# Banded attention branch placed first, and the last pair of a rational network taken in two halves

### Which function is being tuned?

```python
# attention: batch 4, 8 heads, 768 positions, head size 64; n_global = 8, n_local = 96
keep = is_global | is_local
scores = scale * q @ k.T - slopes * dist
a = softmax(where(keep, scores, -1e9));  attn = a @ v

# mixture of experts: 3072 tokens, width 512, 8 experts, hidden 1024, one expert per token
idx = argmax(x @ w_gate);  gate = max(softmax(x @ w_gate))
out[t] = gate[t] * relu(x[t] @ w1[idx[t]]) @ w2[idx[t]]

# rational network: 3072 x 512 -> 2048 -> 512
h = x @ w_in
P = a[0] + a[1]*h + a[2]*h**2 + a[3]*h**3
Q = 1 + |b[0]|*|h| + |b[1]|*h**2
g = P / (Q + 1e-6)
y = g @ w_out
```

### Which lines change?

In the four engines that branch, the test is turned round, so that the banded version stands directly behind the branch and the general one behind it. In the last group, the last pair goes through ScalarE's and VectorE's steps as two halves of one bank each; TensorE signals after the first half of the up product, and its last down product waits for the second half only before its second block. All other pairs go as before.

```diff
-            with dve.If(banded(dve) < 1):
+            with dve.If(banded(dve) > 0):
+                dve_steps()
+            with dve.Else():
...
-            with dve.Else():
-                dve_steps()
```

The same is done for SyncE, ScalarE and TensorE. The two halves:

```diff
+            def at(g, p, half):
+                if half is None:
+                    return p % 2, g * PAIRS + p, slice(0, 2)
+                return p % 2, g * PAIRS + p + half, slice(half, half + 1)
...
             def group(g, last, again):      # ScalarE
                 for p in range(PAIRS):
+                    if last and p == PAIRS - 1:
+                        hidden(g, p, 0)
+                        g_high(g, p - 1)
+                        linear(g, p, 0)
+                        recip(g, p, 0)
+                        hidden(g, p, 1)
+                        linear(g, p, 1)
+                        recip(g, p, 1)
+                        g_high(g, p, 0)
+                        g_high(g, p, 1)
+                        continue
...
             def group(g, last, again):      # VectorE
                 for p in range(PAIRS):
+                    if last and p == PAIRS - 1:
+                        denominator(g, p, 0)
+                        g_low(g, p - 1)
+                        numerator(g, p, 0)
+                        refine(g, p, 0)
+                        quotient(g, p, 0)
+                        denominator(g, p, 1)
+                        numerator(g, p, 1)
+                        refine(g, p, 1)
+                        quotient(g, p, 1)
+                        g_low(g, p, 0)
+                        g_low(g, p, 1)
+                        continue
...
             def up(g, p, halves=False):     # TensorE
...
+                    if halves and i == 0:
+                        mm.then_inc(h2_ps, 1)
                 mm.then_inc(h2_ps, 1)
...
             def down(g, p, again, halves=False):
...
+                        if halves and (i, j) == (1, 0):
+                            pe.wait_ge(g_lo, n + 2)
```

More of the change, by code:

```diff
@@ L350, in load_batch_full @@
                     sp.dma_start(vraw[:, i, :].rearrange("p (h d) -> p h d", h=H), tiled(v, b, i)).then_inc(v_in[i], 16)
-            with sp.If(banded(sp) < 1):
+            with sp.If(banded(sp) > 0):
+                with sp.Fori(1, B) as b:
+                    load_batch(b, True)
+            with sp.Else():
                 with sp.Fori(1, B) as b:
                     load_batch_full(b)
-            with sp.Else():
-                with sp.Fori(1, B) as b:
-                    load_batch(b, True)
             def load_x(t, r, first=False):
@@ L661, in act_full @@
                     evac_o(b, i)
-            with act.If(banded(act) < 1):
+            with act.If(banded(act) > 0):
+                act_steps()
+            with act.Else():
                 with act.Fori(0, B) as b:
                     act_full(b)
-            with act.Else():
-                act_steps()
             def moe_h(t):
@@ L719, in _, with hidden @@
             act.wait_ge(coef_ready, 1)
-            def hidden(g, p):
-                r, n = p % 2, g * PAIRS + p
+            def at(g, p, half):
+                if half is None:
+                    return p % 2, g * PAIRS + p, slice(0, 2)
+                return p % 2, g * PAIRS + p + half, slice(half, half + 1)
+            def hidden(g, p, half=None):
+                r, n, k = at(g, p, half)
                 act.wait_ge(h2_ps, n + 1)
                 if p >= 2 or later(g):
-                    act.wait_ge(g_lo, n - 1)
+                    act.wait_ge(g_lo, g * PAIRS + p - 1)
@@ L728, in hidden @@
                 elif p == 1:
                     act.wait_ge(y_out, 32 * MT)
[L730 to L734, removed]
+                act.activation(quot[r][:, k, :], pair_ps[r][:, k, :], ACT.Abs, scale=coef[:, 4:5])
+                act.activation(rec[r][:, k, :], pair_ps[r][:, k, :], ACT.Square).then_inc(sq_ready, 1)
@@ L735, in linear @@
+            def linear(g, p, half=None):
+                r, n, k = at(g, p, half)
                 if p >= 1 or later(g):
[L737 to L742, removed]
+                    act.wait_ge(g_full, g * PAIRS + p)
+                act.activation(poly[:, k, :], pair_ps[r][:, k, :], ACT.Identity, scale=coef[:, 3:4],
+                               bias=coef[:, 2:3]).then_inc(lin_ready, 1)
@@ L743, in recip @@
+            def recip(g, p, half=None):
+                r, n, k = at(g, p, half)
                 act.wait_ge(den_ready, n + 1)
-                act.activation(rec[r][:, :, :], quot[r][:, :, :], ACT.Ln, bias=coef[:, 6:7]).then_inc(ln_step, 1)
+                act.activation(rec[r][:, k, :], quot[r][:, k, :], ACT.Ln, bias=coef[:, 6:7]).then_inc(ln_step, 1)
                 act.wait_ge(ln_step, n + 1)
-                act.activation(rec[r][:, :, :], rec[r][:, :, :], ACT.Exp, scale=-1.0).then_inc(rec_ready, 1)
@@ L748, in g_high @@
-            def g_high(g, p):
-                r, n = p % 2, g * PAIRS + p
+                act.activation(rec[r][:, k, :], rec[r][:, k, :], ACT.Exp, scale=-1.0).then_inc(rec_ready, 1)
+            def g_high(g, p, half=None):
+                r, n, k = at(g, p, half)
                 act.wait_ge(g_full, n + 1)
@@ L755, in g_high @@
                     act.wait_ge(g_used, g * (PAIRS - 1) + max(p - 1, 0))
-                act.activation(gh[:, r, :, :], quot[r][:, :, :], ACT.Copy).then_inc(g_hi, 1)
+                act.activation(gh[:, r, k, :], quot[r][:, k, :], ACT.Copy).then_inc(g_hi, 1)
             def outputs(g):
@@ L767, in group @@
                 for p in range(PAIRS):
-                    turning = p == PAIRS - 1 and not last
+                    if last and p == PAIRS - 1:
[9 more added lines that the diff above has]
+                        continue
                     hidden(g, p)
@@ L773, in group @@
                     recip(g, p)
-                    if turning:
+                    if p == PAIRS - 1:
                         x2_high(g + 1, 0, pair_ps[0])
                         x2_high(g + 1, 1, pair_ps[1])
+                        g_high(g, p)
                     if not last and p == 3:
                         gate_exp(g + 1)
-                    if p == PAIRS - 1:
-                        g_high(g, p)
                     if p == 0 and again:
@@ L948, in pe_full @@
                         route_rank(b, i // 2, True)
-            with pe.If(banded(pe) < 1):
+            with pe.If(banded(pe) > 0):
+                pe_steps()
+            with pe.Else():
                 with pe.Fori(0, B) as b:
                     pe_full(b)
-            with pe.Else():
-                pe_steps()
             pe.wait_ge(x_ready, NT)
@@ L1051, in _, with up @@
             moe_down(MT - 1, off_last, e_last)
-            def up(g, p):
+            def up(g, p, halves=False):
                 n = g * PAIRS + p
@@ L1065, in up, with down @@
                                    j == 0, j == KB - 1)
+                    if halves and i == 0:
+                        mm.then_inc(h2_ps, 1)
                 mm.then_inc(h2_ps, 1)
-            def down(g, p, again):
+            def down(g, p, again, halves=False):
                 n = g * PAIRS + p
@@ L1094, in group @@
                         down(g - 1, PAIRS - 2, again)
-                    up(g, p)
+                    up(g, p, last and p == PAIRS - 1)
                     if p == 0 and again:
@@ L1111, in _ @@
             down(NG - 1, PAIRS - 2, True)
-            down(NG - 1, PAIRS - 1, True)
+            down(NG - 1, PAIRS - 1, True, True)
         @block.vector
@@ L1495, in _, with at, denominator @@
             CE = 1.0 + 1e-6
-            def denominator(g, p):
-                r, n = p % 2, g * PAIRS + p
+            def at(g, p, half):
+                if half is None:
+                    return p % 2, g * PAIRS + p, slice(0, 2)
+                return p % 2, g * PAIRS + p + half, slice(half, half + 1)
+            def denominator(g, p, half=None):
+                r, n, k = at(g, p, half)
                 dve.wait_ge(sq_ready, n + 1)
-                dve.scalar_tensor_tensor(out=quot[r][:, :, :], in0=rec[r][:, :, :], scalar=coef[:, 5:6],
-                                         in1=quot[r][:, :, :], op0=ALU.mult, op1=ALU.add).then_inc(den_ready, 1)
@@ L1503, in numerator @@
-            def numerator(g, p):
-                r, n = p % 2, g * PAIRS + p
+                dve.scalar_tensor_tensor(out=quot[r][:, k, :], in0=rec[r][:, k, :], scalar=coef[:, 5:6],
+                                         in1=quot[r][:, k, :], op0=ALU.mult, op1=ALU.add).then_inc(den_ready, 1)
+            def numerator(g, p, half=None):
+                r, n, k = at(g, p, half)
                 dve.wait_ge(lin_ready, n + 1)
-                dve.tensor_tensor(poly[:, :, :], pair_ps[r], poly[:, :, :], ALU.mult).then_inc(horner, 1)
+                dve.tensor_tensor(poly[:, k, :], pair_ps[r][:, k, :], poly[:, k, :], ALU.mult).then_inc(horner, 1)
@@ L1507, in numerator @@
                 dve.wait_ge(horner, n + 1)
```

(18 more changed lines are left out.)

### Where does the old version spend its time?

The page is one execution under the profiler, slowest core; times in us unless marked ns, Lnnn a source line. Parts: engine busy times, 40 slices in busy tenths (PEclk is TensorE's granted clock), DMA queues, the critical chain, the costliest instruction groups (busy, mean ns, idle before and its releaser), DMA issues.

```text
span 1187.1 us, 19291 instructions
## 1 busy us (share of the span) xinstructions
PE 1126.0 (95%) x6205; PEld 926.8 (78%) x6206; DVE 701.1 (59%) x1358; ACT 585.4 (49%) x1049; POOL 257.5 (22%) x189
## 2 busy tenths in 40 slices
PE   3999899869999999999998999999999999999996
PEld 2777777748888888888887887888888888888885
DVE  4788788731111111111125996886896896886874
ACT  3777677512222222222234675655655655655652
POOL 1111111144436637627340001000000100100101
PEclk9999999979999999999999999999999999999998
DMA  8987662166557848848563001001001001000000
GB/s 184 306 204 193 185 167 64 47 229 225 168 204 259 271 162 292 284 147 271 182 234 126 1 1 46 27 1 45 27 0 45 27 0 45 27 0 9 27 1 35
DMA packets 138137, 141.46 MB, mean 119 GB/s; under 512 B 100448, under 2 KB 100448, under 8 KB 137056
## 3 DMA queue, kind: packets, MB, share of 16 engines
q0 software_dynamic: 27584, 92.48, 22.3%
q1 hardware_dynamic: 110496, 48.26, 15.3%
HBM read 117.65 MB, written 23.32 MB: 119 GB/s over the span
## 4 chain that ended last, share of the span: by engine, by line
PE 79%; DVE 12%; ACT 3%; issue 3%; DMA 2%; POOL 0%; SPq 0%; POOLq 0%; DVEq 0%; ACTq 0%
PE bank L977 21%; PE bank L979 21%; PE bank L978 21%; PE bank L861 3%; PE bank L824 3%; PE bank L837 2%; PE bank L1008 2%; PE bank L805 2%; DVE poly L1508 1%; PE bank L881 1%; DVE gl L1530 1%; DVE poly L1506 1%; PE bank L972 1%; DMA routed_x<-xt,slot_now 1%; DVE prob L1189 1%
## 5 line engine op out<-in xcount | busy, mean ns | idle before, releaser
L447 POOL TENSOR_TENSOR w_lo<-stage,w_hi 128x2048 fp32r<-128x2048 f32 x32 | 147.4, 4607 | 58.0 <-DMA w_hi<-in_moe_w_dram 26.2
L977 PE MATMUL bank<-w_hi,gh 128*128 128x512 f32 x384 | 151.1, 393 | 2.4 <-DVE gl L1530 2.4
L977 PE MATMUL bank<-x2Th,w_hi 128*128 128x512 f32 x384 | 149.6, 390 | 1.4 <-ACT ybuf L684 0.9
L979 PE MATMUL bank<-w_hi,gl 128*128 128x512 f32 x384 | 150.2, 391 | 0.0
L978 PE MATMUL bank<-w_lo,gh 128*128 128x512 f32 x384 | 150.2, 391 | 0.0
L979 PE MATMUL bank<-x2Th,w_lo 128*128 128x512 f32 x384 | 149.4, 389 | 0.0
L978 PE MATMUL bank<-x2Tl,w_hi 128*128 128x512 f32 x384 | 149.4, 389 | 0.0
L564 POOL DMA_INDIRECT out_dram<-stage,ids x24 | 28.5, 1188 | 523.1 <-ACT stage L764 505.5
L1421 DVE TENSOR_TENSOR hTl<-bank,hTh 128x512 fp32r<-128x512 f32 x62 | 40.0, 686 | 152.2 <-ACT hTh L689 152.2
L1415 DVE TENSOR_TENSOR xTl<-bank,xTh 128x512 fp32r<-128x512 f32 x31 | 21.4, 692 | 158.9 <-ACT xTh L677 158.9
L673 ACT ACTIVATE hbuf<-bank 128x512 f32<-128x512 f32 x62 | 37.1, 599 | 132.8 <-PE bank L979 132.8
(11 more groups left out here) (202 smaller groups left out, 2315.4 us busy)
## 6 DMA issues: line engine op xcount, KB each, us to landing
w_hi<-in_moe_w_dram POOLq DMA_DIRECT2D x32, 1024.0 KB, 6.1
stage<-in_moe_w_dram POOLq DMA_DIRECT2D x32, 1024.0 KB, 8.2
xg<-routed_x SPq DMA_DIRECT2D x31, 256.0 KB, 2.8
routed_y<-ybuf SPq DMA_DIRECT2D x31, 256.0 KB, 5.4
x<-routed_y SPq DMA_DIRECT2D x6, 1056.0 KB, 5.2
kraw<-in_k_dram SPq DMA_DIRECT2D x24, 256.0 KB, 4.2
qraw<-in_q_dram SPq DMA_DIRECT2D x24, 256.0 KB, 4.5
vraw<-in_v_dram SPq DMA_DIRECT2D x24, 256.0 KB, 4.1
```

The costliest lines, as they stand in the source:

```text
L447: pool.tensor_tensor(w_lo[:, at:at + CH], stage[:, c % 2, :], w_hi[:, at:at + CH].bitcast(F32), ALU.subtract).then_inc(chunk_ready, 1)
L977: pe.matmul(dst, lhs_hi, rhs_hi, start=first, stop=False)
L979: return pe.matmul(dst, lhs_lo, rhs_hi, start=False, stop=last)
```

### What were the times without the change?

| | |
|---|---|
| median of 3 runs | 1191.56 us |
| profiled execution, its time | 1188.75 us |
| profiled execution, its span | 1187.1 us |
| TensorE matmul busy | 1126.0 us (95%) |
| VectorE busy | 701.1 us (59%) |
| ScalarE busy | 585.4 us (49%) |
| chain that ended last | PE 79%, DVE 12%, ACT 3%, issue 3%, DMA 2% |

### What did the forecast say?

TensorE was taken to bound both ends only where it idles, with VectorE setting the pace at the end. The end's 4 us plus the start's 1.7 took 1191.56 us to 1185.9 us, range 1182.5 to 1189.3.

### Faster or slower?

New time over old: 0.9937, so faster.

The changed kernel took 1184.62 us (median of 4 runs, 1183.48 to 1185.60) against 1192.11 us (4 runs) for the kernel before in the same runs: ratio 0.9937, 95% interval 0.9920 to 0.9955. That is 7.5 us less; 5.7 us less were forecast, and the range of 1182.5 to 1189.3 us holds it. The profiled execution took 1183.48 us with a span of 1181.9 us, 5.2 us under the profiled one before.

What follows compares the result with a forecast made beforehand.

Steps and rivals of the forecast that it cites:

- Halves close the pause at the end: Kernel's end: VectorE starts the first half at once, ends near 1170.6 us, TensorE's 2.08 us pause nearly closes; about 2 us.
- The 2 us of slow matmuls: Last down product: about nine of 24 matmuls at 0.43 us instead of 0.23; clock stays up, some 2 us saved.
- The jump at the start: Kernel's start: of 4.57 us in issue before VectorE's first step, the register load stays, the jump goes; 1.5 to 2 us.
- The jump at the end is hidden: Attention's end: the new jump falls in idle time, TensorE's 10.03 us for a DMA and VectorE's 6.02 us; no cost.
- The gain of the start is carried through the attention: Start to attention: the 1.5 to 2 us saved for VectorE, ScalarE and TensorE at once is kept through the attention.
- The sum: Whole kernel: 4 us at the end plus 1.7 at the start, 5.7 us off 1191.56, giving 1185.9 us.

### Why was the prediction right, and where its sizes were off?

**The main cause.** Two parts make the 7.5 us, about equal: the halves close a pause of 2.1 us of TensorE at the end, with the slow matmuls behind it, and the banded version directly behind the branch spares the start a jump over the long general version, which cost 4.4 us there. With the last pair in halves alone the kernel took 1188.14 us, 4.3 us less (interval 2.7 to 5.8). With the banded version first alone it took 1187.5 us, 3.6 us less (1.9 to 5.1).

**Halves close the pause at the end: right.** The forecast had VectorE finish the half-size steps just as TensorE runs out of earlier work, so that the 2.08 us pause and the slow matmuls behind it go, 4 us in all. In the changed kernel the last low part ends at 1169.1 us while TensorE, which took up the last down product at 1168.8 us with the first half, is still in one unbroken row of matmuls. With the changed kernel's lead of 1.26 us added, that is 1170.4 us on the clock of the kernel before; the forecast said 1170.6. In the two profiled executions the end gains 4.0 us: the lead over the kernel before is 1.26 us at the end of the stores of the last group but one and 5.27 us at the last store.

**The 2 us of slow matmuls: right in those two traces, not always there.** From the end of the stores of the last group but one to the start of the last store, the six profiled kernels took:

| last pair | branch | time, us | clock behind the pause |
|---|---|---|---|
| whole | kernel before | 77.49 | 1.2 GHz for a while |
| whole | banded first, general left out | 77.40 | 1.2 GHz for a while |
| whole | banded first | 75.91 | 2.4 GHz |
| whole | banded second, general left out | 75.87 | 2.4 GHz |
| halves | kernel before | 73.49 | no pause |
| halves | banded first (the change) | 73.48 | no pause |

All four with a whole pair have the pause of 2.1 us. Behind it the granted clock of the kernel before, and that of the branch order alone (start:end and length in us; busy us of TensorE's matmuls and weight loads, VectorE, ScalarE and GpSimd; the granted clock as a share of 2.4 GHz; DMA share; GB/s):

```profile
1174.00:1176.00 2.00, 2.00 (x7) 1.54 (x6) 0.00 (x0) 0.60 (x1) 0.00 (x0) 0.50 0.00 0
```

```profile
1172.00:1174.00 2.00, 2.00 (x10) 1.63 (x9) 0.00 (x0) 0.60 (x1) 0.00 (x0) 1.00 0.00 0
```

So the halves are worth 2.4 us where the clock stays up, and 1.6 us more where it would have fallen; the forecast had 2 and 2, and took the second for certain.

**The jump at the start: right in kind, too small.** The forecast gave the far jump 1.5 to 2 of the 4.57 us of issue and left the rest to the register load. Measured, VectorE's first step moved from 11.62 to 7.12 us, 4.5 us, and its wait in issue from 5.70 to 1.17 us: the load, compare and branch together take at most 1.2 us, and all the rest was the jump. In the chain the register load ends ahead of the 4.57 us, and is no part of them. With the general version cut to one semaphore increment the same jump is taken and the first step comes at 7.22 us. So the cost lies in how far the target is. The DMA records say what is done in that time: in the first 14 us the kernel before moves these instruction packets (queue, kind: packets, MB, share of 16 engines), four of the five between 8 and 11 us, and the changed kernel none:

```profile
q14 instruction: 4, 0.03, 0.7%
q8 instruction: 1, 0.02, 0.5%
```

From this order in time, and from the short jump's having no such packets, the engine waits for code to be fetched from memory. The Trainium skill, page "Runtime: NRT & Kernel Launch", section "Instruction fetch mechanics", says it: code is streamed ahead in sequence, and "Branching breaks sequential prefetch", a taken branch to code outside what is held having to wait for a DMA fetch. This trace agrees with that rule; the page gives no time for it, and here it is 4.4 us. The Trainium skill, page "Advanced Engine Details and Errata", section "Control Flow Timing", has an unconditional branch at about 51 ns and a compare-and-branch at about 108 ns. The 0.1 us by which the short jump came behind no jump is of that size, the far jump's 4.4 us is not. Not tested is how much of the 4.4 us is due to the attention's input, which keeps the DMA engines over 90% busy for most of the time from 5 to 10 us.

**The jump at the end is hidden: wrong in the traces, and not seen in the whole time.** The forecast put the new jump, over the general version at the attention's end, under TensorE's 10 us and VectorE's 6 us of idle time. The engines' own waits are hidden there: TensorE stood 3.7 us in issue ahead of its count matmul, and the tables that VectorE makes from it were done at 242.8 us, just as the last scatter landed. But the fetched code goes by DMA, at the moment when the last scatters of routed tokens, which are the critical chain, go by DMA too:

| kernel | first VectorE step, us | last two scatter waits, us | instruction packets in 18 us there | of them starting inside each wait |
|---|---|---|---|---|
| before | 11.62 | 3.39, 2.73 | 2 | 0, 0 |
| halves alone | 12.34 | 3.06, 2.95 | 2 | 0, 0 |
| branch order alone | 7.13 | 4.29, 3.69 | 7 | 4, 1 |
| both (the change) | 7.12 | 4.55, 3.47 | 7 | 4, 1 |
| banded first, general left out | 7.09 | 2.72, 2.73 | 0 | 0, 0 |
| banded second, general left out | 7.22 | 2.73, 2.73 | 0 | 0, 0 |

Instruction packets of the changed kernel from 228 to 246 us:

```profile
q14 instruction: 5, 0.04, 1.0%
q8 instruction: 2, 0.03, 0.8%
```

With 7 packets the two waits are 8.0 us together, with 2 they are 6.0 to 6.1, with none 5.45. So in the traces the way out takes back 1.9 us of the 4.5 us and leaves 2.6 us. That the packets hold up the scatters in a queue of the same DMA engines is argued from this order; that the presence of the general code makes the difference is shown, by leaving it out.

The whole times don't show this loss. With the banded version first and the general one left out the kernel took 1187.17 us, with it second and the general one left out 1187.57 us, and with the banded version first and the general one behind it 1187.5 us; by the scatters the first two should be 2.5 us ahead. From the single runs, 19 against 10, they are 0.3 us ahead on average, and a 95% interval of -0.9 to 1.5 us leaves no room for 2.5. So the 1.9 us stand for the profiled executions. The 3.6 us (1.9 to 5.1) that the branch order was timed at hold both 2.6 us and the whole 4.5. Where the scatters' time goes is open; one part is seen in the trace of the branch order alone. Its first expert matmul started only 0.13 us before that of the kernel before, but the clock, at 1.2 GHz in both since TensorE's idle time, was back at 2.4 GHz 2.4 us sooner, and its lead had grown to 1.2 us by 278 us. The row of the kernel before from 252 to 254 us, then its own:

```profile
252.00:254.00 2.00, 2.00 (x6) 1.60 (x5) 0.85 (x7) 0.00 (x0) 0.00 (x0) 0.50 1.07 411
```

```profile
252.00:254.00 2.00, 2.00 (x10) 1.64 (x9) 0.73 (x6) 0.47 (x1) 0.00 (x0) 0.98 1.05 393
```

**The gain of the start is carried through the attention: right, but the pair of profiles hides it.** Of 4.9 us at 60 us only 2.7 us are left at 200 us in the changed kernel's trace. With the banded version second and the general one left out, a lead of 4.3 us at the first ScalarE step was 4.6 us at 120 us; in that kernel the clock did not fall before 141 us. The granted clock tells why less is left in the changed kernel. Stretches of the kernel before, of the halves alone and of the change, in the columns explained above:

```profile
80.00:100.00 20.00, 18.35 (x177) 14.65 (x175) 17.53 (x74) 15.15 (x53) 3.63 (x4) 1.00 0.78 192
130.00:160.00 30.00, 27.00 (x262) 21.61 (x260) 23.92 (x98) 21.25 (x73) 7.75 (x10) 1.00 0.85 233
```

```profile
80.00:100.00 20.00, 18.43 (x158) 14.76 (x155) 15.90 (x68) 13.76 (x48) 1.92 (x2) 0.91 0.71 171
130.00:160.00 30.00, 25.64 (x232) 20.71 (x228) 22.41 (x97) 19.50 (x66) 7.55 (x9) 0.94 0.83 221
```

```profile
80.00:100.00 20.00, 19.30 (x172) 15.85 (x171) 16.42 (x70) 14.13 (x47) 2.73 (x4) 0.93 0.56 143
130.00:160.00 30.00, 27.81 (x254) 22.65 (x254) 23.18 (x97) 20.98 (x71) 6.13 (x8) 0.94 0.92 249
```

Twice in the attention the clock fell to 1.2 GHz for a short while in the changed kernel, and twice as well with the halves alone, whose attention code and branch order are those before (that one lost 3.9 us between 33 and 157 us to it). In the profiled execution of the kernel before it never did, and that execution, at 1188.75 us, is near the fastest of the kernel's 30 runs (1188.01 to 1195.40). Its mean granted clock was 0.990, where those 30 runs had 0.982 to 0.991, with a median of 0.986, and the changed kernel's four 0.985 to 0.987. So nothing ties the falls to the change, most executions of the kernel before had a lower clock than the profiled one, and the two traces understate the gain: 5.2 us by their spans, 7.5 us by the medians.

**The sum: near, in part by luck.** Put right by the traces, the start was forecast 2.8 us too small and the way out 1.9 us too cheap, two errors of opposite sign; the sum is then 6.6 us, or 8.5 us if the loss on the way out doesn't reach the whole time. The 7.5 us timed, with an interval of 5.4 to 9.5, don't decide between these, and hold the forecast 5.7 us as well. The end was sized well for the executions in which the clock falls, and 1.6 us too large for the others.

### What carries over to other kernels?

Put the version that runs directly behind the branch, or keep the other short: a jump over a long unused version cost 4.4 us here at the start, one over a single instruction 0.1 us. Either was worth 3.6 us in the whole time. Look at what else uses DMA where the path that runs has to jump over the unused one: with the fetched code about them, scatters on the critical chain took 1.9 us longer in the traces, though every engine that jumped had time to spare. Then look at the whole time of several runs, which here did not show those 1.9 us. And a final piece of elementwise work with nothing left to hide behind is worth splitting in two if the first half's input is ready early; here that closed a 2.1 us pause at the price of seven more VectorE and six more ScalarE instructions.

### What did the runs show of the hardware?

- In the kernel before, a taken far jump held VectorE and TensorE alike until 11.6 us, 4.3 to 4.4 us longer than the same jump over a short stretch; at the attention's end it cost TensorE 3.4 and 3.7 us of issue.
- A half-size step (128x512) takes 0.68 to 0.75 us on VectorE where the full size (128x1024) takes 1.22 to 1.28: halving costs 0.15 to 0.2 us for the two halves of a step, which the idle time ahead of them pays.
- The granted clock fell to 1.2 GHz for a while in the attention, where TensorE is busy over 90% on the whole: once or twice in each of the five later kernels profiled, at different places, and not at all in the kernel before. One fall took from 0.6 to 2.5 us. In the 4 us before each fall TensorE was busy for only 2.1 to 3.0 us. The kernel before has the same stretch without a fall behind it; first the changed kernel ahead of its fall at 79.3 us, then the kernel before at the same point of its work (busy us of TensorE's matmuls in the first column behind the length, the granted clock in the third from the end):

```profile
75.30:79.30 4.00, 3.02 (x28) 2.24 (x27) 2.54 (x12) 1.99 (x9) 1.87 (x2) 1.00 1.02 253
```

```profile
80.20:84.20 4.00, 3.02 (x28) 2.24 (x27) 2.54 (x12) 1.98 (x9) 1.87 (x2) 1.00 1.01 256
```

- Two falls took 3.9 us in one execution. A difference of a few us between two single profiles says nothing, then, until the granted clock of both has been read.
